# Score matmuls first in each attention round, with repeated bfloat16 mask matmuls and the pooled normalisation on GpSimd

## What was changed

In each round TensorE computes the scores of the new pair before it transposes the pooled probabilities of an older one, and ScalarE and VectorE take the pooled scores ahead of the local ones. The mask matmul is issued three times, each with `start=True`, so that the last stands alone; ahead of the local values two 512-column bfloat16 matmuls write the two banks that the values overwrite. The product of the pooled probabilities with the reciprocal of their sums moves from VectorE to GpSimd, with a semaphore of its own.

```diff
-V_LAG, MIX_LAG = 2, 3
+V_LAG, MIX_LAG, MASKINGS = 2, 3, 3
...
     def gpsimd(e):
...
+        def normalise_pooled(i):
+            n = i % NSM
+            on.wait_ge(soft, (i, "rec"))
+            e.tensor_tensor(pd[:, n, :, :], pd[:, n, :, :],
+                            pooled_stat[:, n, 2, :].unsqueeze(2).broadcast_to([SPH, 4, SP]),
+                            ALU.mult).then_inc(dprob.sem, 1)
...
-        for i in range(PAIRS):
-            if i + 1 < PAIRS:
-                pool_qk(i + 1)
-            pool_v(i)
+        for r in range(PAIRS + 1):
+            if r + 1 < PAIRS:
+                pool_qk(r + 1)
+            if r:
+                normalise_pooled(r - 1)
+            if r < PAIRS:
+                pool_v(r)
...
     def scalar(e):
...
             if r < PAIRS:
-                exp_local(r)
+                exps_pooled(r)
             job((r, 1))
             if r < PAIRS:
-                exps_pooled(r)
+                exp_local(r)
...
     def vector(e):
...
         def less_local(i):
-            on.wait_ge(stat_set, "set")
...
         def max_pooled(i):
+            on.wait_ge(stat_set, "set")
...
         def normalise(i):
...
-            e.tensor_tensor(pd[:, n, :, :], pd[:, n, :, :],
-                            pooled_stat[:, n, 2, :].unsqueeze(2).broadcast_to([SPH, 4, SP]),
-                            ALU.mult).then_inc(soft.sem, 1)
...
+            if r < PAIRS:
+                max_pooled(r)
             job((r, 0))
             if r < PAIRS:
                 less_local(r)
-                max_pooled(r)
...
     def tensor(e):
...
         def scores(i):
...
-            e.matmul(bank[LOCAL][:, 0:2 * NB * BK], ident_b[:, :],
-                     mask_b[:, :].unsqueeze(1).broadcast_to([P, 2, NB * BK]), start=True, stop=False)
+            for n in range(MASKINGS):
+                e.matmul(bank[LOCAL][:, 0:2 * NB * BK], ident_b[:, :],
+                         mask_b[:, :].unsqueeze(1).broadcast_to([P, 2, NB * BK]), start=True,
+                         stop=(n < MASKINGS - 1))
...
         def turn_pooled(i):
...
-                on.wait_ge(soft, (i, "pooled"))
+                on.wait_ge(dprob, i)
...
         def values(i):
...
+            for jb in range(2):
+                e.matmul(bank[MIXED[jb]][:, 0:BANK], ident_b[:, :],
+                         mask_b[:, 0:P].unsqueeze(1).broadcast_to([P, BANK // P, P]), start=True, stop=True)
             local_values(i, (0, 1)).then_inc(pv_first.sem, 1)
...
         for r in range(ROUNDS):
             if r == V_LAG:
                 on.wait_ge(const_in, "gate")
+            if r < PAIRS:
+                scores(r)
             if 0 <= r - V_LAG < PAIRS:
                 turn_pooled(r - V_LAG)
             job((r, 0))
-            if r < PAIRS:
-                scores(r)
             job((r, 1))
```

More of the change, by code:

```diff
@@ L265, in program @@
     dmax = mark("pooled_max", [(i, n) for i in range(PAIRS) for n in ("max", "scaled")])
-    soft = mark("soft", [(i, n) for i in range(PAIRS) for n in ("sum", "eps", "rec", "prob", "turned", "pooled")])
+    soft = mark("soft", [(i, n) for i in range(PAIRS) for n in ("sum", "eps", "rec", "prob", "turned")])
     x_made = mark("x_made", [(i, jb) for i in range(PAIRS) for jb in range(2)])
@@ L283, in program @@
     qk_pooled = mark("qk_pooled", range(PAIRS))
+    dprob = mark("pooled_prob", range(PAIRS))
     v_halved = mark("v_halved", range(PAIRS))
```

## The program it belongs to

```python
def _attn_ref(q, k, v):                       # 4, 8, 576, 64
    q_d = q.reshape(B, H, Sd, factor, D).mean(axis=3)      # factor 4; k_d, v_d likewise
    out_d = sm_attn(q_d, k_d, v_d)            # softmax(scale * q k^T) v, 1e-9 added to the sum
    out_up = np.repeat(out_d, factor, axis=2)
    mask = np.abs(pos[:, None] - pos[None, :]) < factor
    scores = scale * np.matmul(q, k.transpose(0, 1, 3, 2))
    scores = np.where(mask, scores, -1000000000.0)
    scores = scores - np.max(scores, axis=-1, keepdims=True)
    attn = np.exp(scores)
    attn = attn / (np.sum(attn, axis=-1, keepdims=True) + 1e-09)
    out_local = np.matmul(attn, v)
    return (out_up + out_local).astype(np.float32)
```

## The kernel as it stood

| | before |
|---|---|
| median of 3 runs (lowest to highest) | 1185.0 us (1184.15 to 1185.88) |
| profiled execution: own time / span | 1183.82 us / 1181.7 us |
| mean granted TensorE clock | 0.935 |
| busy: PE / weight loads / DVE / ACT / POOL | 96% / 76% / 42% / 28% / 16% |
| chain that ended last | PE 93%, DVE 5%, ACT 1% |
| DMA | 93.90 MB, mean 79 GB/s |

### One profiled run, no edit

The page is one execution under the profiler, slowest core; times in us unless marked ns, Lnnn a source line. Parts: engine busy times, 40 slices in busy tenths (PEclk is TensorE's granted clock), DMA queues, the critical chain, the costliest instruction groups (busy, mean ns, idle before and its releaser), DMA issues.

```text
span 1181.7 us, 18556 instructions
## 1 busy us (share of the span) xinstructions
PE 1137.8 (96%) x8133; PEld 897.3 (76%) x8133; DVE 490.6 (42%) x842; ACT 332.6 (28%) x675; POOL 193.1 (16%) x127
## 2 busy tenths in 40 slices
PE   4999999887999999999999999999999999999998
PEld 3767676346788888888888888888888888888887
DVE  4555553427533533353335334433433353335331
ACT  2433332124222323232224223222322232223220
POOL 5332220104011202020202111011201120302000
PEclk9966555897999999999999999999999999999999
DMA  8676523683001100110101010101100110000111
GB/s 259 217 256 206 179 103 149 255 382 114 30 1 72 72 1 1 72 72 1 35 38 72 1 72 1 72 1 72 48 24 1 72 72 1 1 1 20 44 45 54
DMA packets 13952, 93.90 MB, mean 79 GB/s; under 512 B 1840, under 2 KB 2224, under 8 KB 9776
## 3 DMA queue, kind: packets, MB, share of 16 engines
q1 hardware_dynamic: 12864, 78.04, 18.4%
q10 hardware_dynamic: 1008, 14.68, 3.1%
HBM read 88.00 MB, written 4.72 MB: 78 GB/s over the span
## 4 chain that ended last, share of the span: by engine, by line
PE 93%; DVE 5%; ACT 1%; issue 1%; DMA 0%; SPq 0%; DVEq 0%; ACTq 0%
PE banks L1243 23%; PE banks L1245 22%; PE banks L1244 22%; PE banks L1219 6%; PE banks L1038 2%; PE banks L996 2%; PE banks L984 2%; PE banks L1054 1%; PE banks L1007 1%; PE banks L1148 1%; PE banks L1209 1%; PE banks L1210 1%; PE banks L1126 1%; PE banks L1084 1%; PE banks L1027 1%
## 5 line engine op out<-in xcount | busy, mean ns | idle before, releaser
L1243 PE MATMUL banks<-w_hi,h_hi 128*128 128x512 f32 x1152 | 455.3, 395 | 1.4 <-DVE acc L924 1.4
L1245 PE MATMUL banks<-w_hi,h_lo 128*128 128x512 f32 x1152 | 452.0, 392 | 0.0
L1244 PE MATMUL banks<-w_lo,h_hi 128*128 128x512 f32 x1152 | 449.4, 390 | 0.0
L908 DVE SCALAR_TENSOR_TENSOR h_lo<-banks,h_hi 128x512 fp32r<-128x512 f32 (+1 forms) x320 | 203.8, 638 | 486.8 <-ACT h_hi L652 486.8
L652 ACT ACTIVATE h_hi<-banks 128x512 fp32r<-128x512 f32 (+1 forms) x320 | 177.7, 555 | 590.4 <-PE banks L1219 590.4
L1245 PEld LDWEIGHTS banks<-w_hi,h_lo 128*128 128x128 f32 x1152 | 216.3, 188 | 51.8
L1243 PEld LDWEIGHTS banks<-w_hi,h_hi 128*128 128x128 f32 x1152 | 216.7, 188 | 48.1 <-DVE acc L924 1.9
L1244 PEld LDWEIGHTS banks<-w_lo,h_hi 128*128 128x128 f32 x1152 | 216.7, 188 | 47.7
L490 POOL TENSOR_TENSOR w_lo<-ring,w_hi 128x2048 fp32r<-128x2048 f32 x15 | 69.1, 4609 | 446.5 <-ACT w_hi L627 446.5
L1219 PE MATMUL banks<-cT,tst 128*128 128x512 f32 (+1 forms) x320 | 120.1, 377 | 1.3 <-DVE h_lo L908 1.3
L927 DVE SCALAR_TENSOR_TENSOR acc<-banks,prob,acc 128x512 f32<-128x512 f32 x126 | 93.5, 742 | 18.2 <-PE banks L1245 18.2
(11 more groups left out here) (137 smaller groups left out, 721.5 us busy)
## 6 DMA issues: line engine op xcount, KB each, us to landing
ring<-in_wts SPq DMA_DIRECT2D x25, 2048.0 KB, 8.4
ring<-in_wts ACTq DMA_DIRECT2D x7, 2048.0 KB, 10.2
qk<-in_qk SPq DMA_DIRECT2D x16, 587.0 KB, 5.1
vwin<-in_vwin SPq DMA_DIRECT2D x16, 384.0 KB, 6.2
vraw<-in_vpool SPq DMA_DIRECT2D x16, 288.0 KB
out<-acc SPq DMA_DIRECT2D x18, 256.0 KB, 2.0
mask<-in_mask SPq DMA_DIRECT2D x1, 96.0 KB, 3.5
ident<-in_ident SPq DMA_DIRECT2D x1, 64.0 KB, 3.2
```

Source lines behind the costliest of these rows:

```text
L908: e.scalar_tensor_tensor(out=h_lo[:, g % 2, f, 0:w], in0=z_bank(g, f)[:, 0:w], scalar=0.0, in1=h_hi[:, g % 2, f, 0:w], op0=ALU.max, op1=AL ...
L1243: e.matmul(b[:, :], h_hi[:, g % 2, f, tile], w2_hi[:, f, :], start=(f == 0), stop=False)
L1244: e.matmul(b[:, :], h_hi[:, g % 2, f, tile], w2_lo[:, f, :], start=False, stop=False)
L1245: got = e.matmul(b[:, :], h_lo[:, g % 2, f, tile], w2_hi[:, f, :], start=False, stop=(f == FT - 1))
```

## Expected

TensorE was taken to bound the attention, with the clock deciding: 32 us gained from the clock, less about 11 us for added matmuls and about 10 us more from the moves, some 31 us faster, so 1154 us, range 1130 to 1197.

## Measured

| | before | after |
|---|---|---|
| median of 11 runs (lowest to highest), us | 1185.0 (1182.21 to 1188.68) | 1190.58 (1182.76 to 1193.48) |
| profiled execution: own time / span, us | 1183.82 / 1181.7 | 1189.36 / 1187.5 |
| busy DVE / POOL | 42% / 16% | 40% / 18% |
| chain that ended last | PE 93%, DVE 5% | PE 95%, DVE 3% |

The account below looks back on a forecast made before the run.

Parts of the forecast that it names:

- What bounds the stage: Attention, roughly the first 190 us: TensorE itself is the bound, busy for all 15.00 us from 135 us, at clock 0.50.
- The cost of the added matmuls: TensorE, 16 attention rounds: 1792 more columns a round cost 1.5 us each, 24 us in all, half at 2.4 GHz.
- The clock high for two thirds of the time, worth 32 us: Attention rounds: added full-array matmuls lengthen 2.4 GHz stretches to some two thirds of the time, gaining 32 of 48 us.
- Some 10 us from the moved product and the later transposes: Attention: product moved from VectorE to GpSimd, and later transposes, give about 10 us more; the moves alone some 5 at most.
- The way to the other side: Attention: narrow tiles keep the clock at 1.2 GHz despite the additions; 24 us added, about 1207 us; slower had chance 0.23.

## Review

### Why the prediction was wrong

The forecast was 1154 us, 1130 to 1197, and faster with a chance of 0.73. The kernel became slower, 1190.58 us for 1185.0 us (ratio 1.0037, 1.0021 to 1.0052). The time lies in the range, but that says little for the forecast: the direction is wrong.

**The main cause.** The added full-array matmuls lengthen the stage that TensorE bounds, and they are too few to hold the clock up: it read 0.58 of full speed from 72 to 192 us, against 0.54 before. Put alone into the kernel before, they made it slower by 0.65% (0.36 to 0.95), which lies clear of zero. Without them the changed kernel took 1186.3 us, 1.0005 times before (0.9983 to 1.0027); with them 1.0037. So they cost it 0.0032 of 1185 us, 3.8 us with an uncertainty of about 3 us. Their full price at 1.2 GHz is estimated at 20.6 us (0.72 ns a column, from the run in which 5760 columns a round were added on narrow tiles, for 66 us) to 23.2 us (1.45 us more in each of 16 plain rounds). Some 17 to 19 us of it therefore came back. By the lengths of the local-value groups the clock was high for about 30 us in the profiled execution after, and for about 8 us in that of the changed kernel without the matmuls. At 0.89 us for 1.49 us those 22 us save an estimated 15 us, so the clock accounts for most of what came back.

**What bounds the stage:** right. From 135 to 150 us TensorE was busy for 15.00 us before and 14.33 us after, at a clock of 0.50 both times.

**The cost of the added matmuls**, estimated at 1.5 us a round, 24 us at the low clock: right within some 15%. The trace has 24.5 us more in their records, and the two estimates above are 20.6 and 23.2 us.

**The clock high for two thirds of the time, worth 32 us:** this step failed, and it alone turned the sign. It was a guess: the trace before showed one rise behind wide transposes and a mask matmul, and nothing on how much such work holds the clock. In the profiled execution after, the clock was high for about 30 of some 200 us, against 13 before. The forecast took 48 us for the clock high throughout and two thirds of that, less 11 us for the added matmuls at either clock, plus 10 us from the moves. With the measured share, its own sum has 7 us gained, some 24 us lost and 10 us from the moves, about 6 us slower; that this is near the measured 5.6 us is partly luck, since the 10 us were not there. Mask matmuls and 512-column matmuls stood in every round once values were computed, and in ten of sixteen rounds the local values behind them still took 1.49 us. Two of the five rises came behind the wide router product, two behind transposes with the two 512-column matmuls, and one within local scores that follow three mask matmuls; the same transposes and 512-column matmuls brought no rise in other rounds of the same execution.

That such matmuls can hold the clock is shown: with eight mask matmuls and six of 512 columns a round the clock was 0.88 from 72 to 192 us, and the kernel took 1175.07 us, 0.9906 times before (0.987 to 0.9942), though one of its four executions took 1190.84 us. By the estimate of 0.72 ns a column, 5760 added columns cost 66 us and gave back 78 us; the 1792 of the change gave back 17 for 20.6. It is their breadth that does it: the same columns on 32x32 tiles left the clock low and cost 5.6%.

The Trainium skill (TensorE: Matmul & The Clock Gate, Part 1, "What's actually happening") says that the gate sets the clock by how busy TensorE has recently been. Busy time alone does not account for these runs: with the added columns on narrow tiles TensorE was busy for 50.00 of 50.00 us and the median local-value matmul still took 276 ns, where the version with the same columns over the full array has 211 ns.

**Some 10 us from the moved product and the later transposes:** wrong at this clock. The forecast had itself priced the moves at 5 us at most and then put 10 us into its sum. The changed kernel without the added matmuls is 0.6 us from before, with an interval of 2.0 us faster to 3.2 us slower. The trace before did show an 11.9 us wait for that product, 8.3 us of it in one early round; the wait went, but only 5 us less were waited in all, because mask matmuls then waited for VectorE (3.9 us for 1.4) and gaps of up to 2.2 us opened inside the local scores (4.8 us for 0.4). At the high clock the moves may be worth some 7 us, with an uncertainty of about 5 us: eight mask matmuls and six of 512 columns a round gave 0.9966 in the old order and 0.9906 in the new one. What they save there was not found.

**The way to the other side**, narrow tiles that keep the clock low and about 1207 us: the right mechanism, with too high a price: the clock stayed at 1.2 GHz in ten of sixteen rounds, not in all, and gave back most of what the matmuls cost.

### What to carry to other kernels

Redundant matmuls that are to raise TensorE's clock are a bet with a fixed stake, their columns at the low clock, and a return that has to be measured: here 1792 full-array columns a round lost 0.4%, 5760 gained 0.9%, and 5760 on narrow tiles lost 5.6%. Before such a change is costed, a run with a multiple of the filler tells whether the clock will follow at all. A wait that ends in one early round is no measure of what moving its cause will save; sum what the engine will wait for next.

### What the runs showed of the hardware

In these profiles the granted clock reads 1.00 from the start until its first fall is recorded, whatever the clock was. In the kernel before, the first 60 us read 1.00 while 48 local-value matmuls took 1.49 us, as they did later at 0.50. With the added columns on narrow tiles the whole attention reads 1.00 with a median of 276 ns. So the mean over an execution is no measure of the clock either: four executions of that kernel took 1250.17 to 1256.19 us and read 0.916 to 0.992. The lengths of a repeated group are the better clock. The Trainium skill (TensorE: Matmul & The Clock Gate, Part 1, "Seeing it yourself") warns that the clock's trace events have been seen to be unreliable; the 1.00 beside 276 ns is in line with that.

How long the clock stays high probably differs between executions of one kernel. The kernel before with the added matmuls alone ran from 1184.98 to 1198.85 us; its fastest execution, the only one with a trace, had the clock high in eight of sixteen rounds. The slower ones have no trace, and what decides it was not tested.

The gaps inside the local scores for which the profile names no releaser were 0.4 us in all before, 3.9 us after and 11.4 us with eight mask matmuls and six of 512 columns a round. TensorE's timeline of that kernel has the longest ones at:

```profile
41.60 0.33 PE L1007 MATMUL banks<-qk 64*32 64x32 f32 x17 [2.77 <-issue]
...
62.24 0.54 PE L1007 MATMUL banks<-qk 64*32 64x32 f32 x38 [2.13 <-issue]
...
83.71 0.50 PE L1007 MATMUL banks<-qk 64*32 64x32 f32 x35 [2.80 <-issue]
```

The 2048 KB weight loads that ScalarE issues in that kernel start at 33.79, 53.81 and 73.93 us, so each of these gaps opens some 5 to 7 us after one. Whether the load holds up TensorE's instructions was not tested.
